# Attention's product with v computed token by token and turned afterwards, with its steps at other sites

**Profiler page.** The page is one execution under the profiler, slowest core; times in us unless marked ns, Lnnn a source line. Parts: engine busy times, 40 slices in busy tenths (PEclk is TensorE's granted clock), DMA queues, the critical chain, the costliest instruction groups (busy, mean ns, idle before and its releaser), DMA issues.

```text
span 918.7 us, 20139 instructions
## 1 busy us (share of the span) xinstructions
PE 841.1 (92%) x7922; PEld 745.2 (81%) x7923; DVE 525.8 (57%) x1030; ACT 468.6 (51%) x809; POOL 49.4 (5%) x57
## 2 busy tenths in 40 slices
PE   4799999999999999999999999999994688999995
PEld 3788878887987887788878878888983587999994
DVE  3577655545556455455545564554457576666664
ACT  2566655555556455555555564554443255444442
POOL 0000000000000000000000000000011211111110
PEclk9999999999999999999999999999997799999998
DMA  9811131112113110311121122002016355665653
GB/s 345 286 59 41 42 106 57 59 59 93 59 59 100 63 59 26 104 59 59 56 95 59 56 96 69 24 1 70 1 36 217 115 215 212 227 214 217 221 195 113
DMA packets 40685, 97.38 MB, mean 106 GB/s; under 512 B 5852, under 2 KB 5852, under 8 KB 40608
## 3 DMA queue, kind: packets, MB, share of 16 engines
q1 hardware_dynamic: 37632, 90.21, 28.6%
q0 software_dynamic: 2976, 6.05, 1.8%
HBM read 82.34 MB, written 16.79 MB: 108 GB/s over the span
## 4 chain that ended last, share of the span: by engine, by line
PE 77%; DVE 7%; ACT 7%; issue 4%; DMA 3%; POOL 1%; SPq 0%; ACTq 0%; POOLq 0%; DVEq 0%
PE h_ps L686 26%; PE y_ps L700 24%; PE h_ps L787 8%; PE y_ps L802 7%; PE s_ps L642 5%; ACT L839 2%; DMA xg<-x_mid,idx_from 2%; PE s_ps L606 2%; PE turn L621 1%; ACT L890 1%; PE turn L654 1%; ACT us L867 1%; PE y_ps L642 1%; DMA k_pre<-qk 1%; PE turn L664 1%
## 5 line engine op out<-in xcount | busy, mean ns | idle before, releaser
L686 PE MATMUL h_ps<-xT_hi,in_hi 128*128 128x384 f32 x512 | 179.2, 350 | 2.6 <-DVE xT_lo L1023 1.4
L686 PE MATMUL h_ps<-xT_hi,in_lo 128*128 128x384 f32 x512 | 172.8, 337 | 0.0
L686 PE MATMUL h_ps<-xT_lo,in_hi 128*128 128x384 f32 x512 | 172.4, 337 | 0.0
L866 ACT ACTIVATE hs<-h_ps 128x384 f32<-128x384 f32 x128 | 62.7, 490 | 199.8 <-PE h_ps L686 199.8
L700 PE MATMUL y_ps<-out_hi,g_hi 128*128 128x512 f32 x384 | 151.9, 396 | 4.8 <-DVE g_lo L1100 4.8
L700 PE MATMUL y_ps<-out_hi,g_lo 128*128 128x512 f32 x384 | 151.8, 395 | 0.0
L700 PE MATMUL y_ps<-out_lo,g_hi 128*128 128x512 f32 x384 | 151.3, 394 | 0.0
L1094 DVE TENSOR_SCALAR whole<-us 128x384 f32<-128x384 f32 x128 | 47.2, 368 | 124.2 <-ACT us L867 124.2
L686 PEld LDWEIGHTS h_ps<-xT_hi,in_hi 128*128 128x128 f32 x512 | 96.7, 189 | 8.3 <-issue 1.6
L890 ACT ACTIVATE us<-us 128x384 f32<-128x384 f32 x128 | 67.2, 525 | 68.8 <-DVE us L1096 68.5
L686 PEld LDWEIGHTS h_ps<-xT_lo,in_hi 128*128 128x128 f32 x512 | 96.8, 189 | 2.5
(11 more groups left out here) (147 smaller groups left out, 1243.7 us busy)
## 6 DMA issues: line engine op xcount, KB each, us to landing
raw<-w SPq DMA_DIRECT2D x72, 512.0 KB, 5.4
k_sb<-qk SPq DMA_DIRECT2D x22, 512.0 KB, 4.6
v_sb<-v SPq DMA_DIRECT2D x22, 512.0 KB, 3.5
x_mid<-x SPq DMA_DIRECT2D x24, 256.0 KB, 3.7
out<-x SPq DMA_DIRECT2D x24, 256.0 KB, 3.7
q_sb<-qk SPq DMA_DIRECT2D x22, 256.0 KB, 2.7
in_raw<-w_in SPq DMA_DIRECT2D x4, 1024.0 KB, 14.7
out_raw<-w_out SPq DMA_DIRECT2D x4, 1024.0 KB, 15.2
```

The lines of the kernel that those rows point to most:

```text
L686: last = pe.matmul(h_ps[:, f % 2, 0:BN], w[:, dc, f * P:(f + 1) * P], x[:, half, dc, :], start=(n == 0), stop=(n == 3 * DC - 1))
L866: act.activation(hs[:, f % 2, :], h_ps[:, f % 2, 0:BN], ACT.Copy)
```

**Timings so far.**

| | before |
|---|---|
| median of 3 runs | 922.83 us (921.09 to 925.05) |
| the profiled execution, time | 920.39 us |
| the profiled execution, span | 918.7 us |
| TensorE matmuls busy | 841.1 us (92%), 7922 instructions |
| VectorE busy | 525.8 us (57%) |
| ScalarE busy | 468.6 us (51%) |
| first matmul of the first up starts | 33.99 us |
| mean granted clock of TensorE | 0.983 |

**Computes.**

```python
for c in range(nc):                      # chunks of 32 queries
    q_c = q[:, :, c_start:c_end]
    k_ctx, v_ctx = k[:, :, l_start:r_end], v[:, :, l_start:r_end]   # 16 left, 8 right
    k_full = np.concatenate([mem_k, k_ctx], axis=2)                 # 8 + 56 = 64 keys
    v_full = np.concatenate([mem_v, v_ctx], axis=2)
    scores = scale * np.matmul(q_c, k_full.transpose(0, 1, 3, 2))
    a = np.exp(scores - np.max(scores, axis=-1, keepdims=True))
    a = a / (np.sum(a, axis=-1, keepdims=True) + 1e-09)
    out[:, :, c_start:c_end] = np.matmul(a, v_full)
...
h = x @ w_in
g = h * np.cos(h)
x = g @ w_out
...
# routing: logits = x @ w_gate, one expert a token, relu(x @ w1[e]) @ w2[e], gated, where x @ w_skip > 0
```

**Patch.** The product with v now has the probabilities stationary (64 by 32) and v moving (64 columns), so that it comes out with tokens on partitions. VectorE multiplies it by the reciprocal of the row sums on its way out of PSUM into x_sb (before, it normalised the probabilities), and a new piece "x" on TensorE turns x_sb by four transposes through the bank `turn`, from where ScalarE and VectorE take its high and low parts. Probabilities are turned as soon as exp is done. The pieces of attention and routing stand at other sites, the prologue has another order and other PSUM banks, and the q and k of tiles 1 and 2 are loaded ahead of the v of tiles 0 and 1.

```diff
@@ -38,18 +38,18 @@
 
 
 ATTENTION = []
-for _j, _b in enumerate((0, 10, 20)):
-    ATTENTION += [(_b + 1, "scores", _j), (_b + 2, "exp", _j), (_b + 3, "sum", _j), (_b + 5, "probs", _j),
-                  (_b + 7, "values", _j), (_b + 8, "x", _j)]
-ROUTER = [(4, "x1", 0), (5, "logits", 0), (7, "x1", 1), (8, "logits", 1), (24, "x1", 2),
-          (25, "logits", 2), (26, "route", 0), (27, "rexp", 0), (28, "gate", 0)]
-
-
-PROLOGUE = [("scores", 0), ("scores", 1), ("exp", 0), ("sum", 0), ("exp", 1), ("probs", 0), ("values", 0),
-            ("sum", 1), ("x", 0), ("scores", 2), ("exp", 2), ("probs", 1), ("values", 1), ("w_in", 0), ("sum", 2),
-            ("x", 1), ("probs", 2), ("values", 2), ("w_in", 1), ("x", 2), ("w_in", 2)]
+for _j, _b in enumerate((4, 12, 20)):
+    ATTENTION += [(_b, "scores", _j), (_b + 1, "exp", _j), (_b + 3, "sum", _j), (_b + 5, "probs", _j),
+                  (_b + 7, "values", _j), (_b + 9, "x", _j)]
+ROUTER = [(5, "x1", 0), (7, "logits", 0), (11, "x1", 1), (15, "logits", 1), (19, "x1", 2),
+          (23, "logits", 2), (24, "route", 0), (25, "rexp", 0), (26, "gate", 0)]
+
+
+PROLOGUE = [("scores", 0), ("scores", 1), ("exp", 0), ("exp", 1), ("probs", 0), ("sum", 0), ("scores", 2), ("values", 0),
+            ("exp", 2), ("probs", 1), ("sum", 1), ("x", 0), ("values", 1), ("probs", 2), ("w_in", 0), ("x", 1),
+            ("sum", 2), ("values", 2), ("x", 2), ("w_in", 1), ("w_in", 2)]
 SPLIT_FIRST = 3
-T_STEPS = ("probs", "x1", "logits")
+T_STEPS = ("probs", "x", "x1", "logits")
 
 
 def steps_of(attention, router):
...
@@ -330,10 +333,16 @@
             return isinstance(B, int) and B == -1
 
         def probs_bank(B):
+            return y_ps[:, 0, :] if is_first(B) else turn[:, 0, :]
+
+        def scores_banks(B, j):
+            return h_ps if is_first(B) and j == 1 else s_ps
+
+        def values_bank(B):
+            return y_ps[:, 1:3, 0:HP * HD] if is_first(B) else s_ps[:, :, 0:HP * HD]
+
+        def x_bank(B):
             return h_ps[:, 0, :] if is_first(B) else turn[:, 0, :]
-
-        def x_bank(B, j):
-            return y_ps[:, j, :] if is_first(B) else s_ps[:, 0, :]
 
         def wait_probs_turned(eng, B, j):
 
...
@@ -341,6 +350,13 @@
                 wait(eng, first_full, j + 1)
             else:
                 eng.wait_ge(t_full, use(B, "probs", j) + 1)
+
+        def wait_x_turned(eng, B, j):
+
+            if is_first(B):
+                wait(eng, first_x_full, j + 1)
+            else:
+                eng.wait_ge(t_full, use(B, "x", j) + 1)
 
         def wait_probs_taken(eng, B, j):
 
...
@@ -427,11 +443,11 @@
                 sp.dma_start(out[rows, :], x1[:, j, :]).then_inc(x1_st[j], 16)
 
             load_qk(0, flat(q_sb), flat(k_sb), qk_ld)
+            load_qk(1, flat(q_pre[:, 0]), flat(k_pre[:, 0]), pre_qk_ld[0])
             load_v(0, flat(v_sb), v_ld)
-            load_qk(1, flat(q_pre[:, 0]), flat(k_pre[:, 0]), pre_qk_ld[0])
+            load_qk(2, flat(q_pre[:, 1]), flat(k_pre[:, 1]), pre_qk_ld[1])
             load_v(1, flat(v_pre[:, 0]), pre_v_ld[0])
             load_in(0)
-            load_qk(2, flat(q_pre[:, 1]), flat(k_pre[:, 1]), pre_qk_ld[1])
             load_v(2, flat(v_pre[:, 1]), pre_v_ld[1])
             for n in range(1, 4):
                 load_in(n)
...
@@ -593,10 +609,13 @@
                     else:
                         pe.wait_ge(qk_ld, 32 * loads_of(B, j))
 
-                    wait(pe, s_free, T)
-                    if not is_first(B):
-                        pe.wait_ge(x_free, T)
+                    if is_first(B):
+                        wait(pe, s_free, j - 1)
+                    else:
+                        pe.wait_ge(s_free, T)
+                        pe.wait_ge(v_free, T)
                     carry(pe)
+                    to = scores_banks(B, j)
                     queries = q_pre[:, j - 1, :, :] if ahead else q_sb[:, :, :]
                     windows = k_pre[:, j - 1, :, :, :] if ahead else k_sb[:, :, :, :]
                     for hp in range(HP):
...
@@ -604,7 +623,7 @@
                             rows = slice(par * WIN, (par + 1) * WIN)
                             for c in range(CPT):
                                 last = pe.matmul(
-                                    s_ps[c * CHUNK:(c + 1) * CHUNK, par, hp * WIN:(hp + 1) * WIN],
+                                    to[c * CHUNK:(c + 1) * CHUNK, par, hp * WIN:(hp + 1) * WIN],
                                     queries[rows, hp, c * CHUNK:(c + 1) * CHUNK],
                                     windows[rows, hp, c, :],
                                     start=True, stop=True)
...
@@ -615,7 +634,7 @@
                     else:
                         turn_is_free(B, step, j)
 
-                    pe.wait_ge(norm_done, T + 1)
+                    pe.wait_ge(exp_done, T + 1)
                     to = probs_bank(B)
                     for hp in range(HP):
                         last = pe.transpose(to[:, hp * P:(hp + 1) * P],
...
@@ -629,21 +648,34 @@
                     else:
                         pe.wait_ge(v_ld, 16 * loads_of(B, j))
 
-                    if not is_first(B):
+                    if is_first(B):
+                        wait(pe, v_free, j)
+                    else:
                         pe.wait_ge(s_free, T + 1)
                     carry(pe)
-                    to = x_bank(B, j)
+                    to = values_bank(B)
                     windows = v_pre[:, j - 1, :, :] if ahead else v_sb[:, :, :]
                     for hp in range(HP):
-                        for c in range(CPT):
-                            for par in range(2):
-                                rows = slice(par * WIN, (par + 1) * WIN)
-                                first = hp * P + c * CHUNK
+                        for par in range(2):
+                            rows = slice(par * WIN, (par + 1) * WIN)
+                            for c in range(CPT):
                                 last = pe.matmul(
-                                    to[par * HD:(par + 1) * HD, first:first + CHUNK],
-                                    windows[rows, c, hp * HD:(hp + 1) * HD],
-                                    probsT[rows, hp, c * CHUNK:(c + 1) * CHUNK], start=True, stop=True)
+                                    to[c * CHUNK:(c + 1) * CHUNK, par, hp * HD:(hp + 1) * HD],
+                                    probsT[rows, hp, c * CHUNK:(c + 1) * CHUNK],
+                                    windows[rows, c, hp * HD:(hp + 1) * HD], start=True, stop=True)
                     last.then_inc(v_full, 1)
+                elif step == "x":
+                    if is_first(B):
+                        wait(pe, first_x_free, j)
+                        pe.wait_ge(s_free, 2)
+                    else:
+                        turn_is_free(B, step, j)
+                    pe.wait_ge(v_free, T + 1)
+                    to = x_bank(B)
+                    for hp in range(HP):
+                        last = pe.transpose(to[:, hp * P:(hp + 1) * P],
+                                            x_sb[:, hp, :, :].rearrange("p a d -> p (a d)"), ident[:, :])
+                    last.then_inc(first_x_full if is_first(B) else t_full, 1)
 
             def route(B, step, j):
                 R = B - 1
...
@@ -669,14 +701,17 @@
                 for step, j in todo.get(n, []):
                     if step in ("x1", "logits"):
                         route(B, step, j)
-                    elif step in ("scores", "probs", "values"):
+                    elif step in ("scores", "probs", "values", "x"):
                         attend(B, half, step, j)
 
             def up(B, half, f):
 
                 if f == 0:
 
-                    pe.wait_ge(x_free, tile_of(B - 1, BT - 1) + 1)
+                    if isinstance(B, int) and B == 0:
+                        pe.wait_ge(first_x_free, BT)
+                    else:
+                        pe.wait_ge(t_free, use(B - 1, "x", BT - 1) + 1)
                 if isinstance(B, int) and B == 0 and f % 2 == 0:
                     pe.wait_ge(inlo_done, f // 2 + 1)
                 wait(pe, h_free, FT * B + f - 1)
...
@@ -843,11 +878,11 @@
                     act.activation(probsT[:, :, :].rearrange("p h q -> p (h q)"), probs_bank(B),
                                    ACT.Copy).then_inc(first_free if is_first(B) else t_free, 1)
                 elif step == "x":
-                    act.wait_ge(v_full, T + 1)
+                    wait_x_turned(act, B, j)
 
                     wait(act, h_full, FT * B)
                     act.activation(xT_hi[:, 1 - half, :, j * P:(j + 1) * P],
-                                   x_bank(B, j).rearrange("p (c n) -> p c n", n=P), ACT.Copy).then_inc(xhi_done, 1)
+                                   x_bank(B).rearrange("p (c n) -> p c n", n=P), ACT.Copy).then_inc(xhi_done, 1)
 
             def site(B, half, todo, n):
                 for step, j in todo.get(n, []):
...
@@ -987,17 +1022,19 @@
```

(48 more changed lines are left out.)

**Estimate beforehand.** TensorE was taken to bound the eight blocks, each instruction or wait removed shortening the kernel one for one. Terms summed as 922.8 - 16.4 - 8 - 7 - 5 = 886.4 us; predicted 886 us, range 877 to 898.

**Effect.** Faster: a run takes 4.1% less time than it did.

The changed kernel takes 884.39 us (883.36 to 886.0, 4 runs), the one before in the same runs 921.96 us (920.44 to 925.05): ratio 0.959, 95% interval 0.9559 to 0.9621. The profiled execution took 885.1 us with a span of 883.4 us.

The account below looks back on a forecast made before the run.

Parts of the forecast that it names:

- The product: In the blocks, the product with v in the scores' form makes each tile 0.78 us cheaper, 21 tiles, 16.4 us.
- The logits' copy: Transposes of probs stop waiting for VectorE's copy of logits from the shared bank, as users stand two sites apart: 8 us.
- The copy of y: Transposes of x1 stop waiting for ScalarE's copy, exp moving behind it; down at step 0 may keep part: 7 us.
- The start: Before the first up: shorter products, earlier scores 1 and 2, three added sets of transposes, later w_in: 5 us gained.
- VectorE kept its load: On VectorE, one multiplication of 128x512 replaces another, so its load stays the same.
- The rival of the forecast: x's longer chain delays each block's first up and moved exp delays g_lo: over 5 us a block, some 927 us; slower 0.02.
- After the blocks: The stages after the eight blocks aren't touched by the change.

**Why the prediction was right.**

The forecast was 886 us (877 to 898); 884.39 us was measured. The main cause is TensorE's instruction stream in blocks 1 to 6, where it is never idle for long: they give 34.1 of the 35.3 us between the spans. With the new sites alone (the places of attention's and routing's pieces in the engines' order) those blocks lose 20.6 us, above all because two waits of TensorE end (8.2 us for VectorE's copy of the logits, 9.0 us for ScalarE's copy of y), and the product's new form takes the other 13.6 us (483.99 to 470.42 us).

The sites work by two mechanisms, both forecast and both brought back by a run of their own. With the logits moved back onto the sites of probs, in the changed kernel, TensorE waits 4.2 us for VectorE's copy out of the one bank (888.12 us). With scores and exp of tile 0 moved back ahead of ScalarE's copy of y, TensorE waits 8.9 us for that copy (892.87 us).

Point by point:

- The product, forecast as 0.78 us for each of 21 tiles, 16.4 us. It measured 13.6 us in 18 tiles of blocks 1 to 6, 0.75 us a tile, and 0.3 us in block 0 (82.87 to 82.61 us, each with the new sites). The size per tile was right. The count was the mis-sized part: with the new sites TensorE waits in block 0 for g_lo, the low part of h·cos(h) that down needs, and there less work for it isn't less time. With the old sites in block 0 it is: the changed kernel with these needs 76.5 us for block 0, the kernel before 78.9 us.
- The logits' copy, forecast 8 us: the 8.2 us of waits went. Only about half of it comes from the shared site, as the 4.2 us show. The other half is VectorE coming late to this copy at one of the two shared sites, 25, behind sum and normalisation of the third tile, x1's copy, fraction and g_lo: the wait was about 1.0 us there and 0.3 to 0.4 us at the other. The reason given named just the first.
- The copy of y, forecast 7 of 9.0 us, on the fear that down would keep a part. It kept none: in blocks 1 to 6 the changed kernel's only wait of TensorE is 0.2 us. This term was 2 us too small.
- What no term held: with the new sites alone blocks 1 to 6 lose 20.6 us, 3.4 us more than the two waits' rows. A row of waits counts the idle time alone; an instruction ahead of a wait isn't overlapped either. Start to start in the timelines, that is worth 1.8 us, closer transposes of probs 0.7 us, and another wait that got shorter 0.8 us.
- The start, forecast 5 us: 6.4 us. With the old order and the old loads it starts at 30.28 us, so 3.7 us come from the new form of the product and 2.7 us from order and loads. Profiles with the same prologue differ by up to 1.5 us in this start, so neither part is sharp.
- The step that failed: the sum has no term for what the new sites cost, and they cost 3.9 us in block 0 (78.93 to 82.87 us with the sites alone). VectorE kept its load, as forecast (525.8 to 521.9 us), but in block 0 ScalarE and VectorE also split the weights, g_lo comes late, and down waits for it. With the old sites in block 0 alone it lasts 76.5 instead of 82.6 us and the kernel takes 877.68 us. The rival of the forecast, g_lo delayed by the moved exp, did come true, though in one block of seven, so at no more than 3.9 us against the 5 us a block that it would have needed.
- After the blocks 1.6 us were added, which the forecast had at nothing. This is not shown to be the change's: the changed kernel with the old sites in block 0 alone runs the same instructions there and takes 225.1 us, the kernel before 225.3 and the changed kernel 226.9. The granted clock differs among them. Around the first 96 matmuls of the expert slots, which took 14.14 us against 13.11 before, it was 0.83 against 0.89.

Against the forecast's change of -36.4 us the spans differ by -35.3 and the medians by -37.6. The misses of the terms largely cancel: product +2.5, the two waits -2.2, the gaps beyond them -3.4, start -1.4, block 0 by the sites +3.9, after the blocks +1.6, together +1.0 us. So the sum lies closer than its terms do, and that part is luck.

What makes the product shorter: 64 recorded matmuls of 220 ns took 2.05 us before and 64 of 224 ns 0.86 us after, so on the mean 64 x 0.220 / 2.05 = 7 overlapped, and then 64 x 0.224 / 0.86 = 17. Before, the output of each pair lay on partitions 0 to 63 and 64 to 127; now four matmuls in a row go to four strips of 32 partitions. The page "TensorE: Matmul & The Clock Gate" of the Trainium skill, in "Part 3: Packing small matmuls — row/col tiling", says that matmuls at different tile positions of the array run at the same time; these rows agree, with a factor of 2.4 for the change of shape. The strips are the likely cause and not a shown one: the number of moving columns (32 to 64) and the order of the loops changed with them, and no run separates the three.

**What to carry to other kernels.**

Where TensorE never pauses, count its instructions start to start and look for every wait row with a repeat count: both paid about one for one here (rows of 17.2 us ended and six blocks got 20.6 us shorter; a row of 4.2 us came back and they got 4.0 us longer). Give each piece that uses a single shared bank a site of its own, keep the copy that frees such a bank out of a stretch where its engine is behind, and put an activation of another table set behind the copies that TensorE needs, not ahead of them. Check a schedule against the first round too, where other engines have extra work: the sites that freed six blocks made block 0 longer, and one list for it alone made it 6.1 us shorter.

**What the runs showed of the hardware.**

In the start, up began more slowly in the changed kernel's profile than in that of the kernel before. Windows view, the stretch from the first up to where the matmuls speed up; first the changed kernel (us, busy and instructions of TensorE, its weight loads, VectorE, ScalarE and GpSimd, granted clock, DMA share, GB/s), then the one before:

```profile
27.60:33.50 5.90, 5.90 (x19) 5.90 (x20) 3.04 (x4) 2.75 (x5) 0.00 (x0) 0.50 1.04 394
```

```profile
34.00:37.10 3.10, 3.10 (x10) 3.10 (x11) 1.23 (x1) 0.15 (x1) 0.00 (x0) 1.00 1.05 388
```

The first matmuls of up start 0.32 us apart in both, later ones 0.17 us. In the changed kernel that holds for 5.9 us at a granted clock of 0.50, the 1.2 GHz level. Before, it holds for 3.1 us. The view has 1.00 there, but the first entry of that trace's clock record begins at 37.3 us, just where the pace changes, and a time without an entry counts as full in the view; so the level ahead of it isn't recorded. The page "TensorE: Matmul & The Clock Gate" of the Trainium skill, section "Wait — 56ns, not 53.3ns?", gives the start-to-start time of matmuls at the lower level as columns over 1.2 GHz, which by estimate is 320 ns for 384 columns; the 0.32 us here agree, and by it the array was at the lower level in both.

The changed kernel's TensorE was also idler ahead of its first up (busy for 2.59 us from 20 to 27.6 us) than the one before (9.64 of 14 us), but that doesn't explain the longer slow stretch. With the old sites in block 0 alone the prologue is the same, the first up starts at 27.55 us, TensorE is busy for about as long ahead of it (2.7 of 7.6 us), and the slow pace lasts 3.0 us. Among the five kernels with this prologue it lasts 3.0 to 5.9 us. So a single profile's slow stretch can't be put down to the change.

The clock also moved a comparison at the end of block 7. The kernel with exp of tile 0 early has the changed kernel's sites there, yet block 7 lasts 77.54 us against 75.92. Matmuls of its last down start 0.43 us apart for a stretch and 0.23 us apart later, and the granted clock from 657.5 to 666 us is 0.80, where the changed kernel has 1.00 from 648.2 to 657 us. So 1.6 us of that kernel's difference is the clock's; the 10.1 us in blocks 1 to 6 are not touched by it. The same holds for the two others that last 77.5 us in block 7, with the old sites and with the logits at probs' sites: their last down has such a stretch of 0.43 us too, at a granted clock of 0.50 from 667.8 and from 655.7 us.
